# Attention, experts and a gated layer on one core: the work around the last attention pair put in another order

### What is the reference?

```python
# q, k, v: (2, 8, 768, 64); sinks 4, window 128
scores = scale * np.matmul(q, k.transpose(0, 1, 3, 2))
keep = is_sink | in_window
scores = np.where(keep, scores, -1000000000.0)
a = np.exp(scores - np.max(scores, axis=-1, keepdims=True))
a = a / (np.sum(a, axis=-1, keepdims=True) + 1e-09)
x = np.matmul(a, v)                       # then laid out as 1536 tokens x 512

logits = x @ w_gate                       # 8 experts
P = np.exp(logits - logits.max())
for _ in range(8):                        # rows and columns in turn
    P /= P.sum(1, keepdims=True) + 1e-09
    P /= P.sum(0, keepdims=True) + 1e-09
    P *= N / E
for e in range(E):                        # w1[e]: 512 x 1024, w2[e]: 1024 x 512
    out += P[:, e:e + 1] * (np.maximum(x @ w1[e], 0.0) @ w2[e])

final = ((out @ w_a) * (out @ w_b)) @ w_out   # w_a, w_b: 512 x 1536
```

### What does the change do?

Seven edits, in the lists of four engines. GpSimd makes the low parts of pair 6's outputs ahead of the second weight sums. TensorE waits for `x_ready` ahead of product P6 of the first group and no more ahead of the logits; in each slot of attention the first turn of the next pair comes after both halves of `weigh`. ScalarE takes one tile's exponentials between its first and second copy (it was two), three between the second and the third (it was two), and the weight sums' high parts `ws_hi(0, 1)` come after the output copies of pair 7. VectorE makes the first piece of `ws_lo(0, 0)` and the block sums of pair 6 inside slot 6, and the other two pieces at its end; `token_parts_lo(6)`, the block sums of pair 7 and `ws_lo(0, 1)` follow in slot 7.

```diff
--- before.py
+++ after.py
@@ -560,8 +560,8 @@
                         pool.wait_ge(s["qk_lo"], 2 * PAIRS)
                         weight_sums(0, 0)
                     token_parts_lo(p)
+                outputs_lo(PAIRS - 2)
                 weight_sums(0, 1)
-                outputs_lo(PAIRS - 2)
                 outputs_lo(PAIRS - 1)
 
             token_parts_lo(PAIRS - 1)
@@ -719,7 +719,6 @@
             def logits_of(pi):
 
                 if pi == 0:
-                    pe.wait_ge(s["x_ready"], 1)
                     pe.wait_ge(s["out_lo"], PAIRS - 1)
                     pe.wait_ge(s["gate_lo"], 1)
                 else:
@@ -801,8 +800,8 @@
                 for p in range(PAIRS - 1):
                     weigh(p, (0,))
                     widen(p)
+                    weigh(p, (1,))
                     turn(p + 1, 0)
-                    weigh(p, (1,))
                     pair(p)
                 weigh(PAIRS - 1, (0, 1))
                 pe.wait_ge(s["wide_in"], PAIRS)
@@ -850,6 +849,8 @@
 
             def group(n, pi, opening=False, closing=False):
                 for name in ("P1", "P5", "P2", "P6", "P3", "P7"):
+                    if name == "P6" and opening:
+                        pe.wait_ge(s["x_ready"], 1)
                     if name == "P2" and isinstance(n, int):
                         if n == 0 and pi == 1:
                             pe.wait_ge(s["csum_part"], 5)
@@ -1096,7 +1097,7 @@
                     if p >= 0 and q == 2 and p + 3 < PAIRS:
                         split_pair_hi(p + 3)
                     if p + 2 < PAIRS:
-                        exps(p + 2, (2 * q, 2 * q + 1))
+                        exps(p + 2, (2 * q, 2 * q + 1) if p < 0 else ((0,), (1, 2, 3), (4, 5))[q])
                     if p == -1:
                         copy_turned(p + 1, q)
                 if p == -1:
@@ -1105,7 +1106,7 @@
                     token_parts_hi(p)
                 if p == PAIRS - 3:
                     ws_hi(0, 0, (0, 1, 2))
-                if p == PAIRS - 2:
+                if p == PAIRS - 1:
                     act.wait_ge(s["scores"], 2 * QT * PAIRS)
                     ws_hi(0, 1, (0, 1, 2))
 
@@ -1439,15 +1440,18 @@
                     row_sums(p + 1)
                 if p >= 0:
                     scale_outputs(p, 0)
+                if p == PAIRS - 2:
+                    ws_lo(0, 0, (0,))
                 for q in range(TURNS):
                     if p >= 0 and p + 1 < PAIRS:
                         copy_turned(p + 1, q)
+                    if p == PAIRS - 2 and q == 1:
+                        for x in range(3):
+                            output_sum(p, x)
                     if p >= 0 and q == 0:
                         if p < PAIRS - 1:
                             reciprocals(p + 1)
                         scale_outputs(p, 1)
-                    if p == PAIRS - 1:
-                        output_sum(p, q)
                     if p + 2 < PAIRS:
                         if p >= -1 or q > 0:
                             mask_scores(p + 2, (2 * q, 2 * q + 1))
@@ -1465,10 +1469,11 @@
                 if 2 <= p + 3 < PAIRS:
                     keys_lo(p + 3)
                 if p == PAIRS - 2:
+                    ws_lo(0, 0, (1, 2))
+                if p == PAIRS - 1:
+                    token_parts_lo(p - 1)
                     for x in range(3):
                         output_sum(p, x)
-                    token_parts_lo(p)
-                    ws_lo(0, 0, (0, 1, 2))
                     ws_lo(0, 1, (0, 1, 2))
 
             def logits_out(pi):
```

### What did one profiled run look like?

One profiled execution on the slowest core, in us unless ns is written; L12 is line 12 of the kernel. 1 busy time (PEld: TensorE's weight loads), 2 busy tenths in 40 slices (PEclk: granted clock), 3 DMA queues, 4 the chain that ended last, 5 costly groups with the idle time before them and its releaser, 6 DMA issues.

```text
span 1424.2 us, 21088 instructions
## 1 busy us (share of the span) xinstructions
PE 1393.9 (98%) x7600; PEld 1252.8 (88%) x7600; DVE 778.3 (55%) x1497; ACT 494.1 (35%) x1073; POOL 210.8 (15%) x273
## 2 busy tenths in 40 slices
PE   6997999999999999999999999999999999999999
PEld 5776888889998888899988889998888999999998
DVE  7875674544545354454535445454544666656665
ACT  6883232222324222232423223232322443232331
POOL 3353010110101011010101101010111321101100
PEclk9998999999999999999999999999999999999999
DMA  5310000101000010100001010000100011101002
GB/s 177 102 58 31 31 30 30 60 27 34 30 29 29 29 59 15 44 29 29 29 29 59 15 44 29 29 29 29 60 16 30 15 34 42 32 28 45 30 1 89
DMA packets 51516, 56.65 MB, mean 40 GB/s; under 512 B 4352, under 2 KB 39168, under 8 KB 51456
## 3 DMA queue, kind: packets, MB, share of 16 engines
q1 hardware_dynamic: 51456, 55.87, 11.9%
HBM read 52.71 MB, written 3.15 MB: 39 GB/s over the span
## 4 chain that ended last, share of the span: by engine, by line
PE 95%; DVE 1%; ACT 1%; issue 1%; DMA 0%; POOL 0%; SPq 0%; DVEq 0%
PE ps L704 30%; PE ps L706 30%; PE ps L705 30%; PE ps L628 1%; PE ps L666 1%; PE ps L607 1%; ACT pr L1056 1%; PE ps L643 1%; PE ps L730 1%; PE ps L775 1%; DMA rq<-in_q_dram 0%; PE ps L676 0%; DVE acc L1821 0%; ACT pt L1063 0%; DVE pr L1366 0%
## 5 line engine op out<-in xcount | busy, mean ns | idle before, releaser
L704 PE MATMUL ps<-xoh,wsh 128*128 128x384 f32 x1232 | 413.5, 336 | 0.0
L706 PE MATMUL ps<-xol,wsh 128*128 128x384 f32 x1232 | 412.5, 335 | 0.0
L705 PE MATMUL ps<-xoh,wsl 128*128 128x384 f32 x1232 | 412.1, 335 | 0.0
L704 PE MATMUL ps<-w2h,hh 128*128 128x512 f32 x912 | 360.5, 395 | 0.0
L706 PE MATMUL ps<-w2l,hh 128*128 128x512 f32 x912 | 359.8, 395 | 0.0
L705 PE MATMUL ps<-w2h,hl 128*128 128x512 f32 x912 | 359.6, 394 | 0.0
L1668 DVE SCALAR_TENSOR_TENSOR acc<-ps,g_now,acc 128x512 f32<-128x512 f32 x180 | 135.1, 751 | 201.7 <-PE ps L706 201.7
L704 PEld LDWEIGHTS ps<-xoh,wsh 128*128 128x128 f32 x1232 | 231.3, 188 | 3.8
L705 PEld LDWEIGHTS ps<-xoh,wsl 128*128 128x128 f32 x1232 | 231.3, 188 | 3.7
L706 PEld LDWEIGHTS ps<-xol,wsh 128*128 128x128 f32 x1232 | 231.2, 188 | 0.0
L706 PEld LDWEIGHTS ps<-w2l,hh 128*128 128x128 f32 x912 | 171.7, 188 | 39.8
(11 more groups left out here) (153 smaller groups left out, 1295.5 us busy)
## 6 DMA issues: line engine op xcount, KB each, us to landing
raw<-in_w_dram SPq DMA_DIRECT2D x32, 512.0 KB, 3.4
raw<-in_w_dram SPq DMA_DIRECT2D x16, 1024.0 KB, 5.4
rk<-in_k_dram SPq DMA_DIRECT2D x8, 384.0 KB, 3.8
rq<-in_q_dram SPq DMA_DIRECT2D x8, 384.0 KB, 4.5
vs<-in_v_dram SPq DMA_DIRECT2D x8, 384.0 KB, 4.2
raw<-in_w_a_dram SPq DMA_DIRECT2D x6, 512.0 KB, 3.4
raw<-in_w_b_dram SPq DMA_DIRECT2D x6, 512.0 KB, 3.6
raw<-in_w_out_dram SPq DMA_DIRECT2D x6, 512.0 KB, 3.6
```

The source lines that it names most:

```text
L704: nc.tensor.matmul(o, ah, bh, start=first, stop=False, skip_group_check=True)
L705: nc.tensor.matmul(o, al, bh, start=False, stop=False, skip_group_check=True)
L706: return nc.tensor.matmul(o, ah, bl, start=False, stop=last, skip_group_check=True)
```

### How long did it take before?

| | us |
|---|---|
| median of 3 runs | 1425.8 |
| lowest and highest | 1424.84, 1426.03 |
| the profiled execution | 1426.09 |
| its span in the profile | 1424.2 |
| TensorE (PE) busy | 1393.9 (98%) |
| VectorE (DVE) busy | 778.3 (55%) |
| ScalarE (ACT) busy | 494.1 (35%) |
| GpSimd (POOL) busy | 210.8 (15%) |

### Faster or slower?

The edit saved 0.98% of the run time.

The changed kernel takes 1411.68 us (median of 4 runs, 1411.11 to 1411.86), against 1425.55 us before (median of 4); the ratio is 0.9902, with a 95% interval of 0.9885 to 0.992. That is 13.9 us off. The span of the profiled execution went from 1424.2 to 1410.0 us.

A forecast was written before the change was run, and what follows sets the result against it. The prediction took TensorE to bound the kernel nearly everywhere. Its terms, -10.0 - 2.4 + 0.8 - 0.3 = -11.9 us, gave 1413.9 us, range 1411.0 to 1417.3.

The forecast's parts named there:

- the pair loop: In the pair loop, TensorE's 4.9 us wait for ScalarE's second copy mostly moves to the third copy: minus 0.3 us.
- the idle time ahead of the gate logits: Between last value products and first logit product, the 10.26 us gap closes, logits starting near 109.9: minus 10.0 us.
- The slow logits: The 20 logit products, 5.87 us after the gap, take 3.4 us at 0.17 us each without it: minus 2.4 us.
- New waits in the first expert step: In the first group, new waits are likely from ScalarE's work before its first kept product and VectorE's low parts: plus 0.8 us.

### Why was the prediction right, and where a step of it failed?

The forecast was 1413.9 us, with a range of 1411.0 to 1417.3; measured were 1411.68 us. The direction and the main cause held. The size came out close partly by luck: the gain in the pair loop was missed by 3.5 us, and two losses that were put too low or left out took 1.6 us of that back.

The main cause is the idle time ahead of the gate logits. Before, TensorE waited 10.26 us for the low parts of pair 6's outputs, which GpSimd made only after the second weight sums. The forecast took 10.0 us off for it, and the gap did go to nothing: the logits start at 106.12 us, directly behind the last value products (105.37 to 106.19), and the profiles give 10.3 us for it. With all edits of the end and none of the loop the kernel took 1415.23 us, 10.15 us off the 1425.38 measured beside it for the kernel before. With the whole change but GpSimd's old order it took 1417.93, and 6.2 us of the gap were back. GpSimd's new order alone, with nothing else changed, brought only 2.6 us (1422.75 us): 4.83 us of waiting opened ahead of product P6. So the gain needs GpSimd's order and others of the end's edits; which of those was not tried one by one.

The slow logits were right in kind and a little too large in size. The forecast took 2.4 us off, since 20 products took 5.87 us where the rate right behind them makes 3.4. From the first logit product to P1 it is now 3.58 us, and by the same count it was 5.71, so 2.1 us came off. The granted clock before was 0.50 of full in the 5 us ahead of the logits and 0.53 in the 5 us with most of them; now it is 1.00 throughout. With GpSimd's old order back they took 5.52 us.

New waits in the first expert step were forecast at 0.8 us, and 1.7 us are lost there. They lie where the forecast looked, at ScalarE's kept copy ahead of P6 and at VectorE's third sum ahead of P4. The profile calls 0.3 and 0.9 us of them waiting, but counted from the start of one product to the next the two pauses cost 0.57 and 1.17 us. VectorE was busy for 4.97 to 5.00 of every 5 us in that stretch. A further 0.7 us was not in the forecast: the last slot grew from 5.65 to 6.33 us. There a weight piece put ahead of VectorE's copy took 2.14 us beside a GpSimd subtraction, and the last widening product waited 1.0 us for the reciprocals behind it. With the loop's edits alone, the piece left at its old place, that slot was 5.37 us.

The step that failed is that of the pair loop. The forecast said that the wait for ScalarE's second copy (4.9 us in all) would mostly move to the third copy, since the same four tiles' exponentials still come ahead of it, and counted 0.3 us. The six slots gave 3.8 us; with the loop's edits alone the kernel took 1421.39 us, 4.0 us off. Two things were overlooked.

First, the third copy is late only where ScalarE also casts the second half of the outputs (0.51 us) between the two copies, which it does for pairs 4 to 7. In slots 0 to 3 that cast isn't there, and before the change the third copy was done 0.55 us ahead of the products that need it (0.12 us in slot 5). So most of the wait had room to vanish: with the exponentials alone resplit these slots went from 11.93 to 11.39 us, and slots 4 and 5, where 0.46 us of waiting for the third copy appeared, only to 11.80; the kernel took 1423.4 us.

Second, the forecast gave the turn's new place nothing. It takes 0.23 us off every slot: with the turn alone moved, the slots were about 11.7 us and the kernel took 1423.94, while the wait for the second copy stayed whole (5.6 us). The timelines show the way. VectorE's first copy of a slot used to wait for the end of the value products although the transposes that it reads were long done; with the turn behind these products it waits for the transposes alone and starts 0.23 us sooner in the slot, and the masks and exponentials that follow it come sooner too. With both edits, slots 0 to 3 took 11.15 us and slots 4 and 5 11.57.

So the terms were -10.0 (gap), -2.4 (logits), +0.8 (first step) and -0.3 (loop), and the profiles showed -10.3, -2.1, +1.7 with +0.7 for the last slot, and -3.8. The 0.4 us left to the 14.2 of the two spans lie at the start of the kernel and belong to no edit.

### What carries over to other kernels?

Ahead of the sum, ask of each slot of an unrolled loop whether it has the same work: an operation that only some of them have decides whether a wait vanishes or moves. Ask too how long before its use the next operand is ready, since a wait can only move there by what exceeds that slack. When a queue's order is turned to close a gap, follow the lists of the other engines to the next wait: here GpSimd's order alone turned a 10.3 us gap into 2.85 us and a new wait of 4.83 us, worth 2.6 us, and only with the other lists put in order did the end bring 10.15. An operation moved into an engine's idle time is free only if what it shares with other engines is idle too.

### What did the runs show of the hardware?

A VectorE subtraction with two SBUF inputs (128x512) took 0.68 us with GpSimd idle and 2.14 us beside a GpSimd subtraction of two SBUF tensors; it ended 0.55 us after that one did. With the loop's edits undone the same piece took 1.84 us and again ended 0.55 us after GpSimd's.

TensorE's clock stayed at full after 2.85 us of idle time (the next products took 0.17 us each) and was at half after 4.83 us (0.32 us each, for 3.5 us), both in the kernel with GpSimd's order alone changed. It was at half too after 6.2 us and after 10.3 us. So of two waits in one kernel the longer one cost more than its length.
